# A fused attention and two-MoE kernel: the first-layer product G distributed by three DMA queues, and the first tile's second product begun on half of the split W2

**Profile.** The page is one execution under the profiler, slowest core; times in us unless marked ns, Lnnn a source line. Parts: engine busy times, 40 slices in busy tenths (PEclk is TensorE's granted clock), DMA queues, the critical chain, the costliest instruction groups (busy, mean ns, idle before and its releaser), DMA issues.

```text
span 652.1 us, 15773 instructions
## 1 busy us (share of the span) xinstructions
PE 540.5 (83%) x5236; PEld 325.0 (50%) x5237; DVE 349.6 (54%) x589; ACT 258.4 (40%) x554; POOL 239.2 (37%) x203
## 2 busy tenths in 40 slices
PE   4887778785968996542499999999999999999992
PEld 3676677774733653221255455545455445544440
DVE  4467776663573226846765556666555666321220
ACT  2567776773321002202144344444434344433440
POOL 2465555445000000012235454444555445544221
PEclk9889998887889998776599999999999999999997
DMA  5699999831998999994337565656565654443332
GB/s 140 195 245 256 266 279 263 204 95 52 332 300 302 397 397 407 413 391 138 70 67 148 84 133 81 119 87 143 84 135 85 126 100 51 51 50 40 44 48 32
DMA packets 92630, 111.73 MB, mean 171 GB/s; under 512 B 33216, under 2 KB 58720, under 8 KB 92592
## 3 DMA queue, kind: packets, MB, share of 16 engines
q1 hardware_dynamic: 80624, 87.27, 42.1%
q0 software_dynamic: 11584, 22.89, 22.5%
q10 hardware_dynamic: 384, 1.05, 0.7%
HBM read 87.27 MB, written 21.82 MB: 167 GB/s over the span
## 4 chain that ended last, share of the span: by engine, by line
PE 68%; DVE 10%; DMA 8%; issue 5%; POOL 3%; ACT 2%; SPq 2%; DVEq 0%; POOLq 0%; ACTq 0%
PE ps L925 44%; DMA arena<-in_moe_w_dram 6%; PE ps L916 4%; PE ps L694 3%; PE ps L667 3%; PE ps L663 2%; PE ps L651 2%; PE ps L731 2%; POOL arena L521 1%; POOL arena L526 1%; PE ps L837 1%; PE ps L777 1%; PE ps L808 1%; SPq L372 1%; PE ps L742 1%
## 5 line engine op out<-in xcount | busy, mean ns | idle before, releaser
L925 PE MATMUL ps<-arena 128*128 x1320 | 300.8, 381 | 3.4 <-issue 2.4
L925 PEld LDWEIGHTS ps<-arena 128*128 128x128 f16 x1320 | 126.0, 98 | 143.2 <-issue 11.2
L1535 DVE SCALAR_TENSOR_TENSOR arena<-ps,arena 128x1024 f16<-128x1024 f32 x55 | 67.3, 1224 | 143.2 <-ACT arena L1111 143.2
L1111 ACT ACTIVATE arena<-ps 128x512 f16<-128x512 f32 x110 | 59.7, 594 | 137.0 <-PE ps L916 137.0
L601 POOL DMA_INDIRECT arena<-slot_rows,zeros x55 | 56.1, 1020 | 55.8 <-DMA arena<-slot_rows,zeros 22.0
L610 POOL DMA_INDIRECT out_dram<-arena x27 | 48.9, 1813 | 75.2 <-DMA out_dram<-comb,arena 28.9
L610 POOL DMA_INDIRECT out_dram<-logits,arena x14 | 25.9, 1847 | 51.6 <-ACT logits L1123 36.5
L663 PE MATMUL ps<-arena 128*128 128x16 f32 (+1 forms) x192 | 25.2, 270 | 17.4 <-issue 14.5
L694 PE MATMUL ps<-arena 128*32 128x128 f32 x768 | 25.5, 283 | 15.9 <-POOL arena L526 13.2
L610 POOL DMA_INDIRECT out_dram<-comb,arena x14 | 24.1, 1721 | 37.6 <-DMA out_dram<-logits,arena 30.5
L1500 DVE SCALAR_TENSOR_TENSOR arena<-arena,stat 128x2048 f16<-128x2048 f32 x16 | 37.4, 2343 | 0.0
(11 more groups left out here) (241 smaller groups left out, 727.0 us busy)
## 6 DMA issues: line engine op xcount, KB each, us to landing
arena<-in_moe_w_dram SPq DMA_DIRECT2D x20, 2048.0 KB, 19.1
arena<-in_moe_w_dram SPq DMA_DIRECT2D x12, 1024.0 KB, 5.8
arena<-in_moe_w_dram SPq DMA_DIRECT2D x24, 512.0 KB, 3.4
out_dram<-zeros POOLq DMA_DIRECT2D x2, 3200.0 KB, 18.2
arena<-in_q_dram SPq DMA_DIRECT2D x16, 384.0 KB, 3.9
arena<-in_k_dram SPq DMA_DIRECT2D x16, 384.0 KB, 4.5
arena<-in_v_dram SPq DMA_DIRECT2D x32, 176.0 KB
arena<-arena SPq DMA_DIRECT2D x8, 128.0 KB, 4.9
```

The lines of the kernel that those rows point to most:

```text
L925: last = mm(psY[par], hT[par][:, ph, c, :], W2[:, bass.ds(expert, 1), pw, c, :].rearrange("p o n -> p (o n)"), start=(c == 0 and ph == 0 a ...
L1111: nc.scalar.activation(hT[par][:, 0, 4 * n:4 * n + 4, :].rearrange("p c n -> p (c n)"), psH[par][:, n, :], ACT.Relu).then_inc(relu_act, 1)
L1535: V.scalar_tensor_tensor(out=hT[i % 2][:, 1].rearrange("p c n -> p (c n)"), in0=psH[i % 2].rearrange("p a n -> p (a n)"), scalar=0.0, in1= ...
```

**Old kernel.**

- time, median of 3 runs: 659.48 us (657.35 to 660.03)
- time of the profiled execution: 653.89 us
- span of the profiled execution: 652.1 us
- mean granted TensorE clock: 0.925 of full speed
- busy: PE, DVE, ACT, POOL: 540.5, 349.6, 258.4, 239.2 us
- chain that ended last: PE 68%, DVE 10%, DMA 8%, issue 5%, POOL 3%

**Task.**

```python
logits = x @ w_gate
noisy_logits = logits + np.log1p(np.exp(x @ w_noise)) * noise
top2 = np.argpartition(-noisy_logits, 2, axis=1)[:, :2]     # gates: softmax over the two
out = np.zeros((3072, 512))
for e in range(8):
    for k in range(2):
        mask = top2[:, k] == e
        h = np.maximum(x[mask] @ w1[e], 0.0)                # w1[e]: 512 x 1024
        out[mask] += top2_w[mask, k, None] * (h @ w2[e])    # w2[e]: 1024 x 512
```

**Modification.** The 16 transfers into `Gs` are the same, but six are issued by SyncE, five by ScalarE and five by GpSimd, each queue in the order of `SPREAD`. GpSimd issues its five after the first two gathers of coefficient rows and ahead of the other six, once all of `G16` is there. VectorE signals `w2_half` when the first half of the rest of the first W2 is written; tile 0 waits for that ahead of its first four chunks of `down`, and for `w2_ready` ahead of the other four.

```diff
--- before.py
+++ after.py
@@ -189,6 +189,13 @@
         G16 = at(9, E * FQ, E * FQ).bitcast(F16).rearrange("p (a e n) -> p a e n", a=2, e=E)
 
         Gs = at(10, 0, SLOT).bitcast(F16).rearrange("p (j e n) -> p j e n", j=4, e=E)
+
+        SPREAD = [[(0, 0), (0, 1), (0, 2), (0, 3), (2, 0), (2, 1)], [(1, 0), (1, 1), (1, 2), (1, 3), (3, 0)],
+                  [(2, 2), (2, 3), (3, 1), (3, 2), (3, 3)]]
+
+        def spread_g(r, j):
+            return (Gs[r * Q:(r + 1) * Q, j].rearrange("p e n -> p (e n)"),
+                    G16[j * Q:(j + 1) * Q, r % 2].rearrange("p e n -> p (e n)"))
 
         hT = [at(8, i * F, F).bitcast(F16).rearrange("p (a c n) -> p a c n", a=2, n=P) for i in range(2)]
         csT = [small[:, 512 + i * 64:512 + (i + 1) * 64].bitcast(F16) for i in range(2)]
@@ -247,6 +254,7 @@
         w2_loaded = [sem(f"w2_loaded{i}") for i in range(E)]
         w2_raw = sem("w2_raw")
         w2_ready = sem("w2_ready")
+        w2_half = sem("w2_half")
         w2_peak = sem("w2_peak")
         w2_high = sem("w2_high")
         x1_turned = sem("x1_turned")
@@ -266,6 +274,7 @@
         ghi_ready = sem("ghi_ready")
         glo_ready = sem("glo_ready")
         gs_loaded = sem("gs_loaded")
+        gs_spread = sem("gs_spread")
         kw_zeroed = sem("kw_zeroed")
         chain = sem("chain")
         comb_shifted = sem("comb_shifted")
@@ -465,10 +474,8 @@
             sp.sem_inc(w2_raw, 1)
 
             sp.wait_ge(ghi_ready, E)
-            for r in (0, 2):
-                for j in range(4):
-                    sp.dma_start(Gs[r * Q:(r + 1) * Q, j].rearrange("p e n -> p (e n)"),
-                                 G16[j * Q:(j + 1) * Q, 0].rearrange("p e n -> p (e n)")).then_inc(gs_loaded, 16)
+            for r, j in SPREAD[0]:
+                sp.dma_start(*spread_g(r, j)).then_inc(gs_loaded, 16)
             sp.wait_ge(w2_loaded[1], 16)
             sp.sem_inc(w2_raw, 1)
 
@@ -477,7 +484,8 @@
                 dst = at(k + 1 if k < E - 1 else 9, 0, SLOT).rearrange("p (c n) -> p c n", c=FT)
                 src = w2b[bass.ds(e, 1)].rearrange("o (c p) n -> p (o c) n", p=P)
                 if k == E - 1:
-                    sp.wait_ge(gs_loaded, 16 * 16)
+                    sp.wait_ge(gs_loaded, 16 * 11)
+                    sp.wait_ge(gs_spread, 16 * 5)
                 for n in range(4):
                     sp.wait_ge(added, 16 * (6 * (k - 2) + n + 1))
                     own = slice(n * (FT // 4), (n + 1) * (FT // 4))
@@ -615,7 +623,13 @@
             pool.wait_ge(spare_stored, 16)
             pool.wait_ge(rows_stored, 16)
             pool.wait_ge(slot_row_ready, 1)
-            for i in range(AHEAD):
+            gather(0)
+            gather(1)
+            pool.wait_ge(ghi_ready, E)
+            pool.wait_ge(glo_ready, E)
+            for r, j in SPREAD[2]:
+                pool.dma_start(*spread_g(r, j)).then_inc(gs_spread, 16)
+            for i in range(2, AHEAD):
                 gather(i)
             pool.wait_ge(out_zeroed, 32)
             for i in range(TILES):
@@ -933,16 +947,21 @@
             def place_of(i):
                 return pe.value_load(te[0:1, bass.ds(i, 1)], min_val=0, max_val=E - 1)
 
-            def tile(i, par, last=False, early=False):
+            def tile(i, par, last=False, early=False, first=False):
                 expert = place_of(i)
                 if not last:
                     spread(i + 1, 1 - par)
                     following = expert_of(i + 1)
                 if not early:
                     pe.wait_ge(y2_scaled, i - 1)
-                pe.wait_ge(w2_ready, expert + 1)
+                if first:
+                    pe.wait_ge(w2_half, 1)
+                else:
+                    pe.wait_ge(w2_ready, expert + 1)
                 pe.wait_ge(relu_act, 2 * i + 1)
                 down(i, par, expert, ((0, 0), (0, 1)), range(4))
+                if first:
+                    pe.wait_ge(w2_ready, 1)
                 pe.wait_ge(relu_act, 2 * i + 2)
                 down(i, par, expert, ((0, 0), (0, 1)), range(4, FT))
                 if not last:
@@ -953,10 +972,11 @@
                 down(i, par, expert, ((1, 0),), range(FT)).then_inc(y2_done, 1)
 
             pe.wait_ge(te_ready, 1)
-            pe.wait_ge(gs_loaded, 16 * 16)
+            pe.wait_ge(gs_loaded, 16 * 11)
+            pe.wait_ge(gs_spread, 16 * 5)
             spread(0, 0)
             hidden(0, 0, expert_of(0))
-            tile(0, 0, early=True)
+            tile(0, 0, early=True, first=True)
             tile(1, 1, early=True)
             with pe.Fori(1, (TILES - 1) // 2) as i:
                 tile(i * 2, 0)
@@ -1127,10 +1147,8 @@
                 last = nc.scalar.activation(G16[:, 0, e, :], G[:, e, :], ACT.Copy, scale=sclG[:, e:e + 1])
                 last.then_inc(ghi_ready, 1)
             act.wait_ge(glo_ready, E)
-            for r in (1, 3):
-                for j in range(4):
-                    act.dma_start(Gs[r * Q:(r + 1) * Q, j].rearrange("p e n -> p (e n)"),
-                                  G16[j * Q:(j + 1) * Q, 1].rearrange("p e n -> p (e n)")).then_inc(gs_loaded, 16)
+            for r, j in SPREAD[1]:
+                act.dma_start(*spread_g(r, j)).then_inc(gs_loaded, 16)
 
             act.wait_ge(te_ready, 1)
             place(0, 0, early=True)
@@ -1501,6 +1519,8 @@
                                               op0=ALU.mult, op1=ALU.subtract)
                 if n == 1:
                     last.then_inc(w2_ready, 1)
+                elif k == 0:
+                    last.then_inc(w2_half, 1)
 
             for e in range(E):
                 dve.wait_ge(g_ready, e + 1)
```

**Effect.** Change in run time: -0.44%.

The change makes the kernel a little faster: 656.4 us (median of 20 runs, 652.41 to 658.03) against 659.37 us for the kernel before in the same rounds (20 runs, 655.77 to 660.32). The ratio is 0.9956, 95% interval 0.994 to 0.9973, so 2.9 us less, between 1.8 and 4.0. Timed a second time the ratio was 0.9973 (0.9947 to 1.0), an interval that reaches to no gain at all.

The account below looks back on a forecast made before the run. TensorE, busy 291.8 of 295 us once the tiles start, was taken as the bound, so an earlier start shortens the kernel equally. Gains of 1.0 + 0.8 = 1.8 us, with clock risk, gave 657.8 us, range 655.3 to 660.5.

Parts of the forecast that it names:

- the meeting of the two branches: Bridge between making G and the 55 tiles: G through relu (near 319.0 us) and W2's split (319.95) jointly set the start.
- the 1.8 us of the sum: Start of the first second-layer matmul: 1.0 us from W2's half signal plus 0.8 us from an earlier G.
- The half signal alone is worth 1.0 us.: First W2 split: signal at about 317.65 us, 2.3 us sooner, moves the start only to the relu at 319.0.
- The G branch: G's sixteen moves from 303.87 us, first transpose at 316.24, hidden layer, then first relu half ready near 319.0.
- the W2 branch: Split of the first W2, ending at 319.95 us and releasing the first second-layer matmul at 320.10.
- G about 0.8 us earlier; the DMA engines are already 81% busy.: G's moves: issue time saved, but busy DMA engines and unchanged bytes limit the gain to 0.8 us; relu near 318.2.
- The last issue was to come 1.9 us earlier: G's moves: six instead of eight issues per queue, at 0.94 us each, bring the last issue some 1.9 us earlier.
- If the clock rises at the same moment, half of the gain goes.: First sixteen matmuls (6.09 us): granted clock is 0.50 while TensorE waits; an unchanged rise time would cost half the gain.
- GpSimd's queue is delayed but catches up.: GpSimd's five issues delay six gathers, perhaps the first add (330.35 us) by one or two us; recovered over 55 tiles.

**Why the prediction was right, and where its terms were off.**

**The outcome and its main cause.** A gain of 1.7 us inside half a per cent was forecast (657.8 us, range 655.3 to 660.5); the changed kernel took 656.4 us against 659.37, ratio 0.9956, 2.9 us less (1.8 to 4.0). The main cause is that TensorE begins the tiles 1.43 us earlier: from SyncE's first transfer of G to the first matmul of the second product it is 14.81 and 14.97 us in two profiles, where the kernel before has 16.23 and 16.41. On top of it the granted clock rises sooner behind that matmul, 2.7 to 3.3 us instead of 5.0 to 5.2, which is worth 1.07 us more: the first tile gives way to the next hidden layer at 19.80 us instead of 22.30, both means of two. Together 2.50 us. Of these, 1.9 us are left at the last scaling (334.45 us instead of 336.34), since the tiles between took 0.6 us more, within their scatter. Both figures lie inside both measured intervals (1.8 to 4.0, and 0 to 3.5 us of the second timing).

The path and the meeting of the two branches were right. The number was right in part by luck: of the 1.8 us of the sum the start brought 1.43, from one term too large (1.0 for 0.4) and one too small (0.8 for 1.1), and the clock, which was named only as a risk, added to the gain. The two terms as measured (0.46 and 1.14 us) make 1.60; the rest is that in one of the two profiles of the changed kernel the signal of W2's first half came last, by 0.35 us.

**"Two branches meet, so each half of the change needs the other."** Right, and it was shown with each part by itself. With the three queues alone, G was complete 1.2 us earlier and TensorE then waited 2.38 us for W2's split: ratio 1.0023 (0.9999 to 1.0047). With the half signal alone the tiles began 0.46 us earlier and the ratio was 0.9988 (0.9959 to 1.0017). By time alone neither part can be told from the kernel before; that the half signal alone does less than the whole change is seen in the starts (15.86 us against 14.81 and 14.97), as the intervals of the two ratios overlap.

**"The half signal alone is worth 1.0 us."** This is the term that was mis-sized: 0.37 us by the first profile of before, 0.46 by the mean of its two. The prediction took the start to follow the first relu at once. But TensorE's instruction queue holds two reads of expert numbers into registers there, one on each side of a transpose, and the second with its register work goes on until 0.6 us behind that transpose's start. With the half signal alone, the wait for relu was reached at 324.2 us, with relu done at 323.7. The profile names ScalarE as the releaser, since waits and register instructions count as idle time; the engine named had been done for nearly 0.5 us. The G branch, with this queue at its end, was therefore shorter than the W2 branch by only 0.4 and 0.55 us in the two profiles of before.

**"G about 0.8 us earlier; the DMA engines are already 81% busy."** 1.14 us (means of two: 12.36 to 11.22), so the term was somewhat small and the reason given for it wrong. The last issue was to come 1.9 us earlier; counted from SyncE's first, the last issue of any queue ended at 7.52 and 6.59 us instead of 7.75 and 7.32, and the profile with 6.59 us had the latest G of the four with three queues (11.46 us). SyncE needed 7.52 us for six transfers in the first profile, as long as for eight before (7.50 us). What fell is the engine time of the same packets: G's kept the 16 DMA engines busy for 9.3 us on two queues, and with three queues at most 8.5 to 8.6 us, gathers included. Holding GpSimd's gathers back, with two queues, brought 0.46 us (11.91 us) and left G's packets at 9.3 us, so part of the gain is that fewer small packets run beside G; the rest came only with the third queue. The Trainium skill, "DMA: Bandwidth & Descriptors", section "Rules for kernel authors", says that spreading DMAs over the issuing engines doesn't help bandwidth and only saves issue time. For these transfers inside the chip, of 128 KB and 32 partitions each, the runs differ: 10.94 to 11.46 us with three queues, 11.91 with two and no gathers beside them.

**"If the clock rises at the same moment, half of the gain goes."** The clock did not rise at the same moment, and it added to the gain instead of taking from it. In the first two profiles it rose 3.2 us earlier by the clock's records, for a start 1.4 us earlier, both counted from G's first transfer. With the start at 14.43 to 14.97 us the rise came 2.7 to 3.3 us behind it, with 15.42 to 16.46 us it came 5.0 to 5.4 us behind. Sixteen matmuls then take 4.93 to 5.23 us instead of 6.06 to 6.29. The mean granted clock of a whole execution is 0.917 in 44 executions of the kernels with an early start, against 0.914 in 88 of those with a late one, the kernel before among them. In the profiles this is why the next hidden layer comes earlier by more than the start does: by 2.50 us and not 1.43 against the kernel before, and by 1.96 us and not 0.97 against the one with the half signal alone.

**"GpSimd's queue is delayed but catches up."** Right. The first add came at 329.96 us against 330.35, though TensorE was 2.4 us ahead, so that queue had lost about 2 us on TensorE; at the last tile the add follows ScalarE's result by 0.78 us in both kernels. With the gathers held back, a first add 1.9 us later than before, counted from G's first transfer, went with the shortest run of tiles of all profiles (309.70 us).

**What stays open.** Why a packet of G takes less engine time with three queues was not taken apart: the number of queues, the order of the sixteen transfers and the issuer of each change together, and the profile lists GpSimd's queue as one of another kind (software_dynamic). What brought the clock's rise earlier is known only as something that goes with the start of the tiles, which no run moved by itself: the rise went with the start and not with the first transpose (with the three queues alone the transpose came at 11.18 us and the start at 16.46, and the rise at 21.6 us, as before). That the half signal of W2, and not TensorE's own queue, is last in the changed kernel was seen in one of its two profiles (by 0.35 us), where VectorE's read of the expert's number happened to be long; how often that is so was not measured.

**What to carry to other kernels.**

Where two branches end within half a microsecond of each other, shortening the later one buys only that difference, and shortening the other nothing; measure each part alone to see what the other is worth. Before a wait's releaser is believed, look at what the waiting engine's own sequencer does there: a number read into a register cost about 0.65 us in order here. It might be read before the data is there, which was not tried. And a start that moved by 1.4 us moved the clock's rise by 3.6 us here (means of two profiles of each kernel), so the first passes behind a long idle time are worth reading at both clock levels.

**What the runs showed of the hardware.**

- Reading one number into a register on TensorE's queue took 309 ns of load, 151 ns of register work and 18 ns of a range check, about 0.65 us from one end to the other with the steps between, in order with the matmuls. On VectorE's queue the same kind of read left 1.12 to 1.96 us between two dependent steps, in seven profiles; with the read moved away the next step followed in 0.04 us.
- From the first issue to the first matmul that needs them, 16 transfers of 128 KB between partitions took 10.94 to 11.46 us on three issuing queues (SyncE, ScalarE, GpSimd), on two 12.35 to 12.38 us beside gathers and 11.91 us without. Their 768 packets kept the DMA engines busy for 9.3 us on two queues and at most 8.6 us on three. GpSimd issued five of them in 2.58 us, ScalarE five in 4.5 to 6.0 us, SyncE six in 5.4 to 7.5 us.
- The clock rose to 1.00 either 2.7 to 3.3 us or 5.0 to 5.4 us behind the first matmul of the second product, and nowhere between, in eight profiles whose starts lie only 2.0 us apart.
